# Where the turned-back mix of a fused attention and expert kernel lies in PSUM, and what the mix then waits for

## The chip, the cores and the metric
The kernel runs on one core of a Trainium2 chip. The metric is the time of one execution on the device, in microseconds (us). Five engines of the core work side by side, each through its own queue in its own order: TensorE (PE; its weight loads are listed as PEld), VectorE (DVE), ScalarE (ACT), GpSimd (POOL) and SyncE (SP), which issues most DMAs. They wait for one another by semaphores. TensorE writes only to PSUM, which has 8 banks of 512 float32 values per partition.

## The reference, cut to what matters
Windowed attention (4 batches, 8 heads, 576 tokens, head width 64) is followed by a layer of 8 experts with top-1 routing.

```python
scores = scale * np.matmul(q, k.transpose(0, 1, 3, 2))
mask = (rel >= 0) & (rel < 128)
scores = np.where(mask, scores + bias[None], -1000000000.0)   # bias = -slope * |rel|
attn = np.exp(scores - np.max(scores, axis=-1, keepdims=True))
attn = attn / (np.sum(attn, axis=-1, keepdims=True) + 1e-09)
x = np.matmul(attn, v)                    # then (tokens, 8 heads * 64)
...
logits = x @ w_gate                       # 2304 tokens, 8 experts
expert_idx = np.argmax(logits, axis=1)
...                                       # each token goes to its place in its expert
h = np.maximum(np.einsum('ecd,edf->ecf', disp, w1), 0.0)
y = np.einsum('ecf,efd->ecd', h, w2)
out[i] = gate_w[i] * y[expert_idx[i], pos[i]]
```

## The kernel before, in words
The attention takes roughly the first 135 us, the experts the rest. The attention goes over 18 units of 128 tokens, 9 for each of two spans of batches. A unit is worked on in two steps, four heads (a quad) each, so `batch(0)` and `batch(1)` have 18 steps (`kk`) each. The order of every engine is written out by hand, and several steps are in flight at once:

- PE, in `batch` at step kk: transposes of the q or k rows of a later unit (L1282); transposes of the probabilities of step kk (`turn_probs`, L1324); `turn_back` for step kk-1 (L1354), which multiplies the transposed mix `mixT` by `eye_wg`, an identity beside the gate weights, and so gives 128 columns of x and 16 columns of partial logits for each of two chunks; the scores of step kk+2 (`score`, L1316); and the mix of step kk (`mix`, L1343), first with `v_rows`, then, except in joint units, with `v_step`.
- DVE at step kk: for odd kk the copy of the transposed keys (L930) and the inverse of the sums (L936, L938); `normalise` for step kk-1, which reads what `turn_back` wrote (L949 makes `x_sb`, L955 makes `gate_part` and adds to `back_kept`); then `pick` (L907) and `bias_minimum` (L920) on the scores of step kk+2, the latter adding to `biased`; and, in the last batch, the routing of the first 14 units in pieces (L974 to L1023).
- ACT: copies the mix to `mixT` (L755), the transposed probabilities to `probsT` (L769), and takes the exponentials of step kk+1 (L743).
- POOL: `keep_later` (L624) makes the second half of `probsT` for the mix with `v_step`; `step_v` (L605) makes `v_step`; in steps 4 to 19 of the 36 it also splits weights of the first expert (L616, L617).

PSUM before: banks 0 to 3 are the scores, two (odd = 0 and 1) for even steps and two for odd ones; bank 4 has the transposed probabilities, banks 5 and 6 the mix (`mixT_ps`, 128 columns of each), bank 7 the transposed q and k rows. The output of `turn_back` lies in the score bank of its step's parity with odd = 0. So `turn_back` of step kk-1 waits until DVE has read the first scores of step kk+1 in it (`biased`), and `score` of step kk+2 waits until DVE has read the turned-back mix of step kk-2 (`back_kept`).

In the last batch three pieces of routing on PE stand between `turn_back` and `score`, and write to bank 6: the counts at kk = 4 and kk = 13 (`early_counts`, L1365 and L1360), and at kk = 10 (`FIRST_INVERTED`) nine matmuls of one column (L1436). At kk = 16 and 17 there is no later score, and the mix follows `turn_back` at once.

Of the kernel before, what the change touches and what calls it, by code (L numbers as in the profile page):

```python
# [28 lines left out]
P = 128  # L29
# [5 lines left out]
def attention_moe(nc, q, k, v, w_gate, w1, w2, capacity, out):  # L35
    B, H, S, DH = q.shape
    D, E = w_gate.shape
# [5 lines left out]
    SPANS = B // 2  # L43
    UNITS = SPANS * TI
    STEPS = 2 * TI
# [9 lines left out]
    PAIR = P + 2 * E  # L55
    EARLY = UNITS - FULL
    GROUPS = [(0, EARLY - FULL - 1), (EARLY - FULL - 1, EARLY), (EARLY, UNITS)]
    BY_DVE = UNITS - 2
    FIRST_ROUTED = (0, 2 * FULL + 1)
    FIRST_INVERTED = 2 * FULL + 2  # L60
# [21 lines left out]
    def landed(u):  # L82

        return 16 * sum(len(pieces(m)) for m in range(u % RING, u + 1, RING))
# [5 lines left out]
    with ctx:  # L90
# [11 lines left out]
        def sem(name):  # L102
            return ctx.enter_context(nc.semaphore(name))

        ps = ctx.enter_context(nc.psum_tensor("ps", [P, 8, 512], F32))
# [1 line left out]
        scores_ps = lambda par, odd: ps[:, 2 * par + odd, :]  # L107
        probsT_ps = ps[:, 4, :]
        mixT_ps = ps[:, 5:7, 0:P]
        early_ranks_ps = lambda n: ps[:, 6, 2 * P:2 * P + E * (GROUPS[n][1] - GROUPS[n][0])]  # L110
        turn_ps = ps[:, 7, :]
        back_ps = lambda par: ps[:, 2 * par, 0:2 * PAIR].rearrange("p (c n) -> p c n", c=2)

        first_inverse_ps = ps[:, 6, 2 * P:2 * P + 1]
        late_ranks_ps = ps[:, 4, 0:(FULL + 1) * E]
        inverse_ps = ps[:, 7, 0:COLS]

# [166 lines left out]
        biased = sem("biased")  # L284
# [7 lines left out]
        back_kept = sem("back_kept")  # L292
# [57 lines left out]
        def head(quad, n):  # L350

            return QUAD * quad + [0, 2, 1, 3][n]
# [923 lines left out]
        def _(pe):  # L1276
# [8 lines left out]
            def turn_q(b, i, bank=turn_ps):  # L1285
                u = b * TI + i
                pe.wait_ge(q_landed[u % RING], landed(u))
                turn(q_rows, u, q_turned, bank)

            def turn_k(b, i, bank=turn_ps):  # L1290
                u = b * TI + i
                pe.wait_ge(k_landed[u % RING], landed(u))
                turn(k_rows, u, k_turned, bank)
# [27 lines left out]
            def turn_probs(b, kk, odd):  # L1321
                pe.wait_ge(probs_ready, b * 2 * STEPS + 2 * kk + odd + 1)
                for n in range(2):
                    last = te.transpose(probsT_ps[:, P * (2 * odd + n):P * (2 * odd + n) + P], probs[:, kk % 2, 2 * odd + n, :],  # L1324
                                        ident[:, :])
                last.then_inc(probs_turned, 1)

            def mix(b, kk):

                i, quad = divmod(kk, 2)  # L1330
                u = b * TI + i
                values = [v_rows[:, u % RING, :]] + ([v_step[:, u % 2, :]] if i > 0 else [])
                if quad == 0:
                    pe.wait_ge(v_landed[u % RING], landed(u))
                pe.wait_ge(probsT_whole, b * STEPS + kk + 1)
                for part, left in enumerate(values):
                    if part == 1:
                        pe.wait_ge(v_stepped, b * (TI - 1) + i)
                        pe.wait_ge(probsT_later, b * (STEPS - 2) + kk - 1)
                    for n in range(2):  # L1340
                        for odd in range(2):
                            h = head(quad, 2 * odd + n)
                            last = te.matmul(mixT_ps[DH * odd:DH * odd + DH, n, :], left[:, DH * h:DH * h + DH],  # L1343
                                             probsT[:, part, 2 * odd + n, :],
                                             start=(part == 0), stop=(part == len(values) - 1))
                last.then_inc(mixed, 1)

            def turn_back(b, kk):

                i, quad = divmod(kk, 2)  # L1350
                pe.wait_ge(biased, min(b * 2 * STEPS + 2 * (kk + 2) + 1, SPANS * 2 * STEPS))
                pe.wait_ge(mixT_ready, b * STEPS + kk + 1)
                for c in range(2):
                    last = te.matmul(back_ps(kk % 2)[:, c, :], mixT[:, c, :], eye_wg[:, 2 * quad + c, :],  # L1354
                                     start=True, stop=True)
                last.then_inc(turned_back, 1)
# [22 lines left out]
            def early_counts(n):  # L1379

                lo, hi = GROUPS[n]
                dst = early_ranks_ps(n)
                own_units(dst, lo, hi, True)
                for u in range(lo):
                    count(dst, lo, (lo, hi), ones_b[:, :], onehot[:, u, :])
                count_joint(dst, lo)
                if n == 0:
                    count(dst, lo, (lo + 1 + FULL, hi), ones_b[:, :], onehot[:, lo, :])
                    count_chain(dst, lo, lo + 1, hi - 2, hi)
                else:  # L1390
                    count_chain(dst, lo, lo + 1, hi - 2, hi)
                return count(dst, lo, (hi - 1, hi), ones_b[:, :], onehot[:, hi - 2, :], stop=True)
# [11 lines left out]
            def batch(b, first=False, last=False):  # L1404
                for kk in range(STEPS):
                    i, quad = divmod(kk, 2)
                    turns = not (last and i + 2 >= TI)
                    tb, ti = b + (i + 2) // TI, (i + 2) % TI
                    if turns and quad == 0:
                        if not (first and kk == 0):  # L1410
                            pe.wait_ge(kT_ready, tb * TI + ti)
                        turn_q(tb, ti)
                    if turns and quad == 1:
                        pe.wait_ge(qT_ready, tb * TI + ti + 1)
                        turn_k(tb, ti)
                    if last and kk == STEPS - 4:

                        pe.wait_ge(kT_ready, UNITS)
                        pe.wait_ge(first_landed, 16)
                        for c in range(DC):  # L1420
                            ins = te.transpose(turn_ps[:, c * P:(c + 1) * P], first_rows[:, c * P:(c + 1) * P],
                                               ident[:, :])
                        ins.then_inc(first_turned, 1)
                    turn_probs(b, kk, 0)
                    turn_probs(b, kk, 1)
                    if first and kk == 1:
                        pe.wait_ge(wg_landed, 48)
                    if not (first and kk == 0):
                        turn_back(b + (kk - 1) // STEPS, (kk - 1) % STEPS)
                    if last and kk == FIRST_INVERTED:  # L1430

                        lo, hi = GROUPS[0]
                        pe.wait_ge(tiles_placed, hi)
                        pe.wait_ge(onehots_ready, hi)
                        for u in range(lo, hi):
                            ins = te.matmul(first_inverse_ps, in_tile[:, u, :], in_column[:, u, 0:1],  # L1436
                                            start=(u == lo), stop=(u == hi - 1))
                        ins.then_inc(first_inverted, 1)
                    if last and kk in (4, FIRST_ROUTED[1] + 4):

                        n = 0 if kk == 4 else 1
                        pe.wait_ge(onehot_ready, n + 1)
                        early_counts(n).then_inc(ranked, 1)
                    if not (last and kk + 2 >= STEPS):
                        if not first or kk >= 2:
                            pe.wait_ge(back_kept, b * STEPS + kk - 1)
                        score(b + (kk + 2) // STEPS, (kk + 2) % STEPS)
                    if last and kk == FIRST_INVERTED:
                        pe.wait_ge(first_kept, 1)
                    if last and kk in (4, FIRST_ROUTED[1] + 4):  # L1450
                        pe.wait_ge(early_kept, 1 if kk == 4 else 3)
                    mix(b, kk)

            pe.wait_ge(ident_done, 1)
# [13 lines left out]
            turn_k(0, 1, ps[:, 6, :])  # L1468
            score(0, 1)
            batch(0, first=True)  # L1470
            pe.wait_ge(consts_done, CONSTS)
            batch(1, last=True)
# [125 lines left out]
            pe.wait_ge(back_kept, SPANS * STEPS - 1)  # L1598
            first_tile_chunks(0, range(1))
            turn_back(1, STEPS - 1)  # L1600
            first_tile_chunks(0, range(1, DC)).then_inc(first_hidden_done, 1)
            pe.wait_ge(onehots_ready, EARLY)
# [33 lines left out]
            with pe.If(rest > 0):  # L1636
                with pe.Fori(0, TABLE) as extra_tile:
                    with pe.If(extra_tile < rest):
                        n = pe.snap(extra_tile + E)
# [27 lines left out]
```

## Time and profile before

| | |
|---|---|
| median of 3 runs | 388.97 us (388.69 to 389.12) |
| the profiled execution | 388.75 us, of which the span is 387.0 us |
| mean granted TensorE clock | 0.992 of full speed |
| PE busy | 370.0 us (96%), 2978 matmuls |
| PE weight loads busy | 318.8 us (82%) |
| DVE busy | 252.1 us (65%) |
| ACT busy | 202.2 us (52%) |
| POOL busy | 145.1 us (37%) |

The span is from the first to the last instruction of the profiled execution; 1.75 us of its time lie outside. The busy shares are means over stages with different limits. In a timeline a row gives the start, the time from the first start to the last end, the engine, line and operation, the tiles, and in square brackets how long the engine had sat idle and what ended that. Matmuls overlap, so the time in a PE row reaches into the next row; the start of the next weight load (PEld) says when PE went on. The table is from the page of the profile; the rows below are from its other views.

### The profile page before, as it was taken

Reading aid. Unit: us, or ns where it says so; the run is one execution under the profiler, and the core shown is the slowest. Engines: PE = TensorE matmul, PEld = TensorE weight load, DVE = VectorE, ACT = ScalarE, POOL = GpSimd, SP = SyncE. Lnnn points to the kernel's source line nnn. Section 1 sums busy time; section 2 is a strip of 40 time slices with the busy share of each in tenths; the row PEclk is TensorE's granted clock in tenths of the full one; section 3 lists DMA queues with packets and bytes.
Section 4 is the critical chain, followed back from the end, with each engine's and each line's share of the span. In section 5 each row is a group of like instructions: output and inputs, shape, how many; then the busy total and the mean of one; then the engine's idle time right before and its main releaser. Section 6 shows DMA issues by size and latency. Waiting matters only on the chain.

```text
span 387.0 us, 8491 instructions
## 1 busy us (share of the span) xinstructions
PE 370.0 (96%) x2978; PEld 318.8 (82%) x2978; DVE 252.1 (65%) x798; ACT 202.2 (52%) x535; POOL 145.1 (37%) x192
## 2 busy tenths in 40 slices
PE   7999999998999998999999999999999999999990
PEld 6787778876877677989989989988989998989980
DVE  6788677799978763767966547556777775542120
ACT  2978878887777612664635424444637644411100
POOL 7558989945643342423042043034033240011011
PEclk9999999999999999999999999999999999999996
DMA  8999999999851111687687365664776666001001
GB/s 163 202 320 204 226 227 232 256 257 218 187 85 56 55 29 56 205 256 257 197 268 229 117 200 179 171 180 169 241 257 232 191 221 209 2 28 45 3 25 51
DMA packets 81326, 64.90 MB, mean 168 GB/s; under 512 B 63982, under 2 KB 63982, under 8 KB 81264
## 3 DMA queue, kind: packets, MB, share of 16 engines
q1 hardware_dynamic: 73600, 52.19, 51.0%
q0 software_dynamic: 3840, 11.03, 8.6%
q10 hardware_dynamic: 3824, 0.80, 1.2%
q8 instruction: 46, 0.75, 0.9%
q14 instruction: 16, 0.13, 0.1%
HBM read 54.56 MB, written 11.02 MB: 169 GB/s over the span
## 4 chain that ended last, share of the span: by engine, by line
PE 78%; POOL 10%; DVE 5%; issue 2%; DMA 2%; ACT 1%; SPq 1%; DVEq 0%; POOLq 0%
PE ps L1485 59%; PE ps L1343 4%; PE ps L1316 4%; POOL weights_sb L617 4%; PE ps L1354 3%; PE ps L1282 2%; PE ps L1478 2%; PE ps L1324 2%; DMA q_rows<-in_q 2%; POOL probsT L624 2%; POOL v_step L605 2%; POOL weights_sb L616 2%; DVE ps L907 1%; DVE probs L920 1%; PE ps L1400 0%
## 5 line engine op out<-in xcount | busy, mean ns | idle before, releaser
L1485 PE MATMUL ps<-weights_sb,hiddenT 128*128 128x512 f32 x480 | 118.5, 393 | 0.0
L1485 PE MATMUL ps<-rowsT_hi,weights_sb 128*128 128x256 f32 (+2 forms) x512 | 115.0, 303 | 1.0 <-DVE rowsT_lo L1163 1.0
L1485 PEld LDWEIGHTS ps<-weights_sb,hiddenT 128*128 128x128 f32 x480 | 87.6, 188 | 16.6 <-DVE hiddenT L1182 0.2
L857 ACT ACTIVATE hiddenT<-ps 128x384 fp32r<-128x384 f32 (+1 forms) x64 | 30.6, 478 | 111.8 <-PE ps L1485 111.6
L1485 PEld LDWEIGHTS ps<-rowsT_hi,weights_sb 128*128 128x128 f32 x512 | 85.8, 188 | 2.6 <-issue 1.4
L1190 DVE TENSOR_TENSOR weights_sb<-raw,weights_sb 128x1024 fp32r<-128x1024 f32 x56 | 68.4, 1222 | 17.1 <-ACT weights_sb L845 16.9
L1485 PE MATMUL ps<-rowsT_lo,weights_sb 128*128 128x256 f32 (+2 forms) x256 | 76.7, 300 | 0.0
L1182 DVE SCALAR_TENSOR_TENSOR hiddenT<-ps,hiddenT 128x384 fp32r<-128x384 f32 (+1 forms) x64 | 34.5, 539 | 56.0 <-ACT hiddenT L857 55.8
L845 ACT ACTIVATE weights_sb<-raw 128x1024 fp32r<-128x1024 f32 x56 | 58.9, 1052 | 0.0
L682 POOL DMA_INDIRECT gathered<-x_rows,src_row x21 | 23.1, 1098 | 91.9 <-DVE weight_now L1176 87.3
L743 ACT ACTIVATE probs<-probs,mins 128x128 f32<-128x128 f32 x144 | 55.6, 392 | 0.6 <-DVE mins L920 0.4
L696 POOL DMA_INDIRECT out<-y_sb,dst_row x21 | 24.0, 1144 | 80.0 <-DVE y_sb L1196 76.4
L1485 PEld LDWEIGHTS ps<-rowsT_lo,weights_sb 128*128 128x128 f32 x256 | 48.1, 188 | 1.2
L624 POOL TENSOR_SCALAR_AFFINE_SELECT probsT<-probsT 128x512 f32<-128x512 f32 x32 | 20.4, 636 | 42.0 <-ACT probsT L769 40.5
L1316 PE MATMUL ps<-kT,qT 64*64 64x192 f32 (+3 forms) x480 | 28.8, 332 | 0.0
L743 ACT ACTIVATION_READ_ACCUMULATOR probs<-probs,mins 128x1 f32 x144 | 27.7, 192 | 0.0
L1354 PE MATMUL ps<-eye_wg,mixT 128*128 128x144 f32 x144 | 24.2, 291 | 2.6 <-DVE mins L920 2.6
L769 ACT ACTIVATE probsT<-ps 128x512 f32<-128x512 f32 x36 | 21.4, 595 | 10.2 <-PE ps L1324 10.2
L907 DVE COPY_PREDICATED ps<-later,ps 128x256 f32<-128x256 int32 (+1 forms) x64 | 22.1, 391 | 5.2 <-PE ps L1316 5.1
L949 DVE TENSOR_TENSOR x_sb<-ps,inv_sums 128x256 f32<-128x256 f32 x36 | 15.3, 424 | 15.5 <-PE ps L1354 13.6
L1196 DVE TENSOR_SCALAR y_sb<-ps,weight_now 128x512 f32<-128x512 f32 x23 | 16.1, 746 | 14.0 <-PE ps L1485 14.0
L1343 PE MATMUL ps<-probsT,v_rows 128*64 128x128 f32 x288 | 23.7, 285 | 0.3 <-issue 0.2
(175 smaller groups left out, 489.0 us busy)
## 6 DMA issues: line engine op xcount, KB each, us to landing
raw<-in_moe_w SPq DMA_DIRECT2D x64, 512.0 KB, 4.7
q_rows<-in_q SPq DMA_DIRECT2D x16, 256.0 KB, 5.9
v_rows<-in_v SPq DMA_DIRECT2D x16, 256.0 KB, 5.4
x_rows<-x_sb SPq DMA_DIRECT2D x16, 256.0 KB, 4.9
k_rows<-in_k SPq DMA_DIRECT2D x14, 256.0 KB, 6.3
k_rows<-in_k ACTq DMA_DIRECT2D x2, 256.0 KB, 7.0
v_rows<-in_v SPq DMA_DIRECT2D x4, 128.0 KB, 5.8
v_front<-in_v SPq DMA_DIRECT2D x4, 128.0 KB, 6.2
```

Source lines behind the costliest of these rows:

```text
L624: g.affine_select(out=probsT[:, 1, :, :], in_=probsT[:, 0, :, :], compare_op=ALU.is_gt, fill=0.0, base=0, pattern=[[0, QUAD], [-1, P]], ch ...
L696: g.indirect_dma_start(out, bass.IndirectOffsetOnAxis(ap=rows[:, i:i + 1], axis=0), y_sb[:, i, :], None, bounds_check=N - 1, oob_is_err=Fa ...
L743: last = nc.scalar.activation(pr, pr, ACT.Exp, bias=mins[:, kk % 2, n:n + 1], scale=-1.0, accum_out=sums[:, i, h:h + 1])
L845: nc.scalar.activation(weights_sb[:, parity(e), 2 * layer, RAW * j:RAW * (j + 1)], raw[:, j, :], ACT.Copy).then_inc(w_hi[layer], 1)
L857: nc.scalar.activation(hiddenT[0][c % RINGED][:, 0:P * size], hiddenT_ps(c, P * size), ACT.Relu).then_inc(hiddenT_hi, 1)
L907: vec.copy_predicated(both[:, :, 2 * P - earlier[i]:2 * P], later[:, own].bitcast(I32).unsqueeze(1).broadcast_to([P, 2, earlier[i]]), both ...
L1182: vec.scalar_tensor_tensor(out=hiddenT[1][c % RINGED][:, 0:P * size], in0=hiddenT_ps(c, P * size), scalar=0.0, in1=hiddenT[0][c % RINGED][ ...
L1190: vec.tensor_tensor(weights_sb[:, parity(e), 2 * layer + 1, part], raw[:, j, :], weights_sb[:, parity(e), 2 * layer, part].bitcast(F32), A ...
L1316: ins = te.matmul(scores_ps(kk % 2, odd)[rows, 2 * P * n + first:2 * P * n + last], qT[part, u % 2, h // 2, rows], keys, start=True, stop= ...
L1343: last = te.matmul(mixT_ps[DH * odd:DH * odd + DH, n, :], left[:, DH * h:DH * h + DH], probsT[:, part, 2 * odd + n, :], start=(part == 0), ...
L1354: last = te.matmul(back_ps(kk % 2)[:, c, :], mixT[:, c, :], eye_wg[:, 2 * quad + c, :], start=True, stop=True)
L1485: ins = te.matmul(dst, left[a], right[c], start=first and n == 0, stop=last and n == 2)
```

## The change
The output of `turn_back` moves from the scores' bank to banks 5 and 6, one chunk in each, beside the 128 columns of the mix: columns 128 to 271 for one parity and 272 to 415 for the other. The small outputs of the early counts in bank 6 move from column 256 to column 416. Nothing is computed otherwise, and no engine's instructions change their order. The waits do: `turn_back` no longer waits for `biased`; `score` waits for `biased` of step kk, which `turn_probs` of that step implies, and no longer for `back_kept`; `mix` of step kk waits for `back_kept` of step kk-1; and so do the three pieces of routing that write bank 6.

```diff
-        early_ranks_ps = lambda n: ps[:, 6, 2 * P:2 * P + E * (GROUPS[n][1] - GROUPS[n][0])]
+        early_ranks_ps = lambda n: ps[:, 6, P + 2 * PAIR:P + 2 * PAIR + E * (GROUPS[n][1] - GROUPS[n][0])]
...
-        back_ps = lambda par: ps[:, 2 * par, 0:2 * PAIR].rearrange("p (c n) -> p c n", c=2)
+        back_ps = lambda par: ps[:, 5:7, P + PAIR * par:P + PAIR * (par + 1)]
-
-        first_inverse_ps = ps[:, 6, 2 * P:2 * P + 1]
+        first_inverse_ps = ps[:, 6, P + 2 * PAIR:P + 2 * PAIR + 1]
...
             def turn_back(b, kk):
                 i, quad = divmod(kk, 2)
-                pe.wait_ge(biased, min(b * 2 * STEPS + 2 * (kk + 2) + 1, SPANS * 2 * STEPS))
                 pe.wait_ge(mixT_ready, b * STEPS + kk + 1)
...
                         turn_back(b + (kk - 1) // STEPS, (kk - 1) % STEPS)
+                    if last and kk in (4, FIRST_INVERTED, FIRST_ROUTED[1] + 4):
+                        pe.wait_ge(back_kept, b * STEPS + kk)
...
                     if not (last and kk + 2 >= STEPS):
-                        if not first or kk >= 2:
-                            pe.wait_ge(back_kept, b * STEPS + kk - 1)
+                        pe.wait_ge(biased, b * 2 * STEPS + 2 * kk + 2)
                         score(b + (kk + 2) // STEPS, (kk + 2) % STEPS)
...
                         pe.wait_ge(early_kept, 1 if kk == 4 else 3)
+                    pe.wait_ge(back_kept, b * STEPS + kk)
                     mix(b, kk)
```

The waits on PE in an ordinary step with its semaphores in brackets (`v_landed2` is the arrival of a tile of v), first before:

```order
L1354 MATMUL ps<-eye_wg,mixT 128x144 [waits mixT_ready,biased]
L1354 MATMUL ps<-eye_wg,mixT 128x144
L1316 MATMUL ps<-kT,qT 64x192 [waits kT_ready,qT_ready,back_kept]
L1316 MATMUL ps<-kT,qT 64x192 x7
L1343 MATMUL ps<-probsT,v_rows 64x128 [waits probsT_whole,v_landed2]
```

and the same step now:

```order
L1353 MATMUL ps<-eye_wg,mixT 128x144 [waits mixT_ready]
L1353 MATMUL ps<-eye_wg,mixT 128x144
L1316 MATMUL ps<-kT,qT 64x192 [waits kT_ready,qT_ready,biased]
L1316 MATMUL ps<-kT,qT 64x192 x7
L1343 MATMUL ps<-probsT,v_rows 64x128 [waits probsT_whole,v_landed2,back_kept]
```

No instruction has moved; `back_kept` now stands before the mix, with only the scores between it and `turn_back`. On PE at kk = 4 of the last batch, where the counts stand between `turn_back` and the scores, before:

```order
L1354 MATMUL ps<-eye_wg,mixT 128x144 [waits mixT_ready,biased]
L1354 MATMUL ps<-eye_wg,mixT 128x144
L1365 MATMUL ps<-onehot,below 128x72 [waits onehot_ready]
...
L1316 MATMUL ps<-kT,qT 64x192 [waits kT_ready,qT_ready,back_kept]
L1316 MATMUL ps<-kT,qT 64x192 x7
L1343 MATMUL ps<-probsT,v_rows 64x128 [waits probsT_whole,v_landed1,early_kept]
```

and now:

```order
L1353 MATMUL ps<-eye_wg,mixT 128x144 [waits mixT_ready]
L1353 MATMUL ps<-eye_wg,mixT 128x144
L1364 MATMUL ps<-onehot,below 128x72 [waits onehot_ready,back_kept]
...
L1316 MATMUL ps<-kT,qT 64x192 [waits kT_ready,qT_ready,biased]
L1316 MATMUL ps<-kT,qT 64x192 x7
L1343 MATMUL ps<-probsT,v_rows 64x128 [waits v_landed1,probsT_whole,back_kept,early_kept]
```

Here `back_kept` stands directly behind `turn_back`, with nothing on PE between them.

## Rows read from the trace of the kernel before

**Rows 1.** Busy time of each engine in two stretches: us, PE, PEld, DVE, ACT, POOL.
```profile
40.00:60.00 20.00, 20.00 (x261) 15.91 (x254) 15.57 (x84) 15.82 (x63) 17.66 (x22) 1.00 1.01 228
80.00:100.00 20.00, 18.89 (x257) 15.01 (x258) 18.76 (x94) 15.14 (x60) 9.00 (x13) 1.00 1.02 237
```
**Rows 2.** Waits of PEld, 20 to 140 us: total, times, longest.
```profile
PEld ps L1354 <- DVE mins L920: 3.5, 4, 1.3
```
**Rows 3.** Timeline of an ordinary step (kk = 15 of batch 0) and the next turn-back.
```profile
63.34 0.55 PEld L1354 LDWEIGHTS ps<-eye_wg,mixT 128*128 128x128 f32 x4
...
64.59 0.18 DVE L955 TENSOR_TENSOR gate_part<-ps,inv_sums 128x32 f32<-128x32 f32 x1
...
64.84 0.42 PEld L1343 LDWEIGHTS ps<-probsT,v_rows 128*64 128x64 f32 x8 [0.28 <-issue]
...
66.69 0.55 PEld L1354 LDWEIGHTS ps<-eye_wg,mixT 128*128 128x128 f32 x4
```
**Rows 4.** Timeline of the first turn-back's reader and mix (kk = 1 of batch 0).
```profile
16.78 0.42 PEld L1343 LDWEIGHTS ps<-probsT,v_rows 128*64 128x64 f32 x8 [0.23 <-issue]
...
16.98 0.18 DVE L955 TENSOR_TENSOR gate_part<-ps,inv_sums 128x32 f32<-128x32 f32 x1
```
**Rows 5.** Timeline of the last batch, kk = 1 and kk = 3.
```profile
77.86 0.42 PEld L1343 LDWEIGHTS ps<-probsT,v_rows 128*64 128x64 f32 x8 [0.28 <-issue]
...
78.11 0.18 DVE L955 TENSOR_TENSOR gate_part<-ps,inv_sums 128x32 f32<-128x32 f32 x1
...
83.59 0.64 POOL L624 TENSOR_SCALAR_AFFINE_SELECT probsT<-probsT 128x512 f32<-128x512 f32 x1 [2.66 <-ACT probsT L769]
...
83.64 0.60 DVE L936 TENSOR_TENSOR sums_eps<-sums,eps 128x8 f32<-128x8 f32 x1
...
84.12 0.42 PEld L1343 LDWEIGHTS ps<-probsT,v_rows 128*64 128x64 f32 x8 [0.28 <-issue]
...
84.86 0.18 DVE L955 TENSOR_TENSOR gate_part<-ps,inv_sums 128x32 f32<-128x32 f32 x1
```
**Rows 6.** Timeline of the last batch, kk = 4 to 6.
```profile
86.64 0.10 PEld L1365 LDWEIGHTS ps<-onehot,below 128*128 128x128 bf16 x1
...
88.33 0.76 DVE L907 COPY_PREDICATED ps<-later,ps 128x256 f32<-128x256 int32 x2 [0.33 <-PE ps L1316]
...
91.56 0.42 PEld L1343 LDWEIGHTS ps<-probsT,v_rows 128*64 128x64 f32 x8 [0.28 <-issue]
...
93.54 0.18 DVE L955 TENSOR_TENSOR gate_part<-ps,inv_sums 128x32 f32<-128x32 f32 x1
...
94.72 0.08 DVE L920 DVE_READ_ACCUMULATOR2_ANT mins<- 128x1 f32 x1
...
94.85 0.54 PEld L1354 LDWEIGHTS ps<-eye_wg,mixT 128*128 128x128 f32 x4 [1.34 <-DVE mins L920]
```
**Rows 7.** Timeline of the last batch, kk = 10 and 11.
```profile
110.25 0.42 PEld L1343 LDWEIGHTS ps<-probsT,v_rows 128*64 128x64 f32 x8 [0.57 <-issue]
...
110.83 0.76 DVE L907 COPY_PREDICATED ps<-later,ps 128x256 f32<-128x256 int32 x2 [0.63 <-PE ps L1316]
...
113.61 0.42 PEld L1343 LDWEIGHTS ps<-probsT,v_rows 128*64 128x64 f32 x8 [0.28 <-issue]
...
115.27 0.18 DVE L955 TENSOR_TENSOR gate_part<-ps,inv_sums 128x32 f32<-128x32 f32 x1
```
**Rows 8.** Timeline of the last batch, kk = 13 to 15.
```profile
120.41 0.10 PEld L1365 LDWEIGHTS ps<-onehot,below 128*128 128x128 bf16 x1
...
125.41 0.42 PEld L1343 LDWEIGHTS ps<-probsT,v_rows 128*64 128x64 f32 x8 [0.28 <-issue]
...
126.16 0.18 DVE L955 TENSOR_TENSOR gate_part<-ps,inv_sums 128x32 f32<-128x32 f32 x1
...
129.28 0.42 PEld L1343 LDWEIGHTS ps<-probsT,v_rows 128*64 128x64 f32 x8 [0.28 <-issue]
```
**Rows 9.** Timeline of the last batch, kk = 16, where no score follows the turn-back.
```profile
132.12 0.18 DVE L955 TENSOR_TENSOR gate_part<-ps,inv_sums 128x32 f32<-128x32 f32 x1
...
132.41 0.45 PEld L1343 LDWEIGHTS ps<-probsT,v_step 128*64 128x64 f32 x8 [0.26 <-issue]
```

## The prediction
> **What bounds the kernel now.** I read the views in this order: busy time by stretches, the waits, then the timeline of PEld and DVE step by step over the attention. The first says that PE is the busy engine, but not alone: POOL works 17.66 of 20 us in a stretch of batch 0, where it splits weights, and DVE works 18.76 of 20 us in the stretch of the last batch in which it also routes [rows 1]. The waits name the one stall that the change removes: PEld waits for the minima that `turn_back` needs, 3.5 us in four places [rows 2]. All else hangs on one comparison, made at each of the 35 steps with a turn-back: when has DVE finished reading the turned-back mix (the end of `gate_part`), and when did PE start the mix. Before, the mix did not care; now it may not start earlier than that end and the time a semaphore takes. That time is 0.05 us: the minima end at 94.80 and the weight load they release starts at 94.85 [rows 6].
>
> **An ordinary step costs nothing.** `turn_back` starts at 63.34, `gate_part` ends at 64.77, and the mix starts at 64.84 [rows 3]. 64.77 + 0.05 = 64.82, so the scores, which lie between, cover the reading, by 0.02 us here and by 0.06 in the steps of the other parity. The cover is thin. If the wake-up takes 0.05 longer, each such step slips by 0.03, but POOL, the busiest engine beside PE in batch 0, would hide that. Two numbers of these rows serve below: `gate_part` ends 1.43 after the start of the turn-back at best (1.39 where DVE has nothing else to do first), and the next turn-back starts 1.85 after the mix (64.84 to 66.69), 1.46 at kk = 15 of the last batch, where no rows are transposed.
>
> **Batch 0.** At kk = 1 `gate_part` ends at 17.16 and the mix started at 16.78 [rows 4]: +0.43, and PE is then alone on the path. Of the two steps with a short score (kk = 16, 17) the first is off by 0.10, which POOL hides, the second by 0.14. Together +0.57.
>
> **The last batch**, as a ledger of how far PE is behind its old times. DVE is behind with its routing at every second step, and each time the mix must now wait for it; before, PE ran ahead and paid less, one step later, at the minima.
> - kk = 1: `gate_part` ends at 78.29, so the mix starts at 78.34 and not 77.86 [rows 5]: +0.48. At kk = 2 PE's lag covers DVE's.
> - kk = 3: DVE is behind by 0.13 from its pick, and `gate_part` ended at 85.04 against a mix at 84.12 [rows 5]. Plainly shifted it would end at 85.16, the mix at 85.21: +1.09. But `sums_eps` took 0.60 there, ending with POOL's `keep_later` at 84.23 to 84.24, where the same instruction takes 0.15 to 0.16 elsewhere. POOL's instruction follows PE and comes 0.48 later, DVE's 0.13 later, so DVE is now through before POOL begins: 0.45 less, +0.64. The ends are +0.64 and +1.09; I take the lower.
> - kk = 4: the old wait of 0.21 for the minima goes, so the turn-back is at +0.44, 86.61. The counts now wait for its reading: 86.61 + 1.39 + 0.05 = 88.05 and not 86.64 [rows 6]. +1.41. Nothing on PE covers this.
> - kk = 5: DVE's pick waits for the scores behind the counts, and from it (88.33) to the end of `gate_part` (93.72) DVE had no pause: 5.39 us [rows 6]. The pick moves by 1.41 to 89.74, the end to 95.13, the mix from 91.56 to 95.18: +3.62.
> - kk = 6: turn-back at 95.18 + 1.85 = 97.03 and not 94.85 [rows 6]: +2.18. That is what the removed wait of 1.34 gives back.
> - kk = 7 and kk = 9: two waits of the size of kk = 1, `gate_part` 0.28 and 0.36 later than the mix, +0.34 and +0.43 with the wake-up: +2.95.
> - kk = 10: the one-column matmuls wait as the counts did, +0.96 to +3.91; the old wait of the mix for DVE's copy of the first slot, 0.29 of the 0.57 idle [rows 7], goes: +3.62.
> - kk = 11: the pick now follows the scores as in other steps, 0.94 after their start, at 114.00. Before it was at 110.83, some 0.74 later after its scores than elsewhere [rows 7], for which I see no cause; if that stays, 0.74 comes on top. From pick to the end of `gate_part` it was 4.62 (110.83 to 115.45): now 118.62, and the mix at 118.67 and not 113.61 [rows 7]: +5.06. At kk = 12 the removed wait gives back 1.13: +3.93.
> - kk = 13: the counts wait again, 1.00: +4.94 [rows 8]. kk = 14: `gate_part` from 126.34 to 131.28, the mix at 131.33 and not 125.41: +5.92. kk = 15: turn-back 1.46 later, 132.79; DVE's end is 134.28, the mix at 134.33 and not 129.28 [rows 8]: +5.05.
> - kk = 16, 17: the mix follows the turn-back at once, so its first half must wait. It starts at 132.30 + 0.05 = 132.35; the second half, 0.39 behind it, at 132.74 and not 132.41 [rows 9], for it had waited for POOL anyway. Twice 0.35: +5.75.
>
> The score's own removed wait was never the last to end: 0. After the attention nothing waits for a fixed time: PE goes on to the first expert's tile, DVE to the last routing, both shifted by the same amount. Sum: 0.57 + 5.75 = 6.3 on the profiled execution's own 388.75 (span 387.0 and 1.75 around it), or 395.05. That execution is 0.22 below the median of the runs, which makes 395.3; I say 395.2.
>
> **Ends.** Upwards 0.45 (kk = 3) and 0.74 (kk = 11): 7.5, or 396.3. Downwards the 0.57 of batch 0 and about 0.7 of other holds of DVE by POOL (the same pattern at kk = 5, twice) could go: 5.0, or 393.8. Removal alone, with no new wait, would be at the most 3.5.
>
> A page of the Trainium skill says why the 0.60 may shrink: "SBUF — State Buffer", section "SBUF: two separate sides". VectorE and GpSimd share one pair of ports, which is locked for a whole instruction, also against a VectorE operation with two inputs in SBUF; who starts first has it. By this the sum has +0.64 at kk = 3, without it +1.09 and a total of 6.8. The trace agrees: POOL starts at 83.59, DVE at 83.64, and DVE ends 0.01 after POOL.
>
> **Rivals.**
> 1. The waits merely change places: DVE's lag is one debt, paid at the mix where it was paid at the turn-back. For it: the stalls are at the same steps. Against it: before, PE had a turn-back and half a step of lead, and the counts had no such wait at all. The three bare waits alone are 3 x 0.97 = 2.9, the batch 0 term 0.57, and 3.3 are given back: 0 to +1, 389.0 to 390.0. Chance 5%.
> 2. Faster. The place is the mix of the last batch. If DVE's lag there shrinks because `turn_back` and scores come earlier, `gate_part` ends before the mix in nearly all steps and only the bare waits remain, partly hidden by `early_kept`: -3.5 + 2 = -1.5, 387.5. It decides from the point where DVE ends within 0.8 us of the scores' start; at kk = 5 it ends 2.97 after it, with the engine at 94% [rows 1, 6]. Chance 4%.
> 3. The pauses of PE grow, and the granted clock falls from 2.4 to 1.2 GHz behind them. The longest pause before was 1.34 us and the clock stayed at 1.00 in that stretch [rows 1, 6]; the new one at kk = 5 is about 2.2 (score over at about 93.0, mix at 95.18). If one step of 3.35 us ran at half speed behind each of the three long pauses: +10, 405. Chance 4%. The Trainium skill, "TensorE: Matmul & The Clock Gate", section "HAM oscillation — how this bites in real kernels", names idle gaps between matmuls as what sends the clock down; no pause of this length is in the trace.
> 4. As forecast, but with both upper ends: 396.3 to 397. That is within the forecast's range.
>
> **How the numbers follow.** Forecast and 4 together 87%: 395.2. I take 392.8 to 397.2 as the range; it leaves out the cases 1 to 3 (13%) and a little of the forecast's own spread. A difference of 0.2% (0.8 us) is about what a measurement of this kernel can tell from none. Faster by more: 4%; within: 4%; slower: 92%.
>
> **What would show it.** In the profile after: PEld no longer waits at the turn-back for `mins`, but at L1343 for `gate_part`, most at kk = 5, 11 and 14, with about 2.5, 1.7 and 1.3 us, the drain of the scores included; PEld waits about 1 us before the counts at kk = 4 and 13 and before the one-column matmuls; batch 0 ends within 1 us of before; the last turn-back is some 6 us later; the expert stage is as long as before. I am wrong if the mixes at kk = 5 and 11 start less than 1.5 us late, if the clock is below 1.00 in the last batch, or if the experts change.

## The result and the profile after

The changed kernel takes 396.81 us in the median of 4 runs (395.04 to 396.96), the kernel before 389.01 us: a ratio of 1.0191 (1.017 to 1.0212; ratios are of the means). The forecast was 395.2 us with a range of 392.8 to 397.2. The profiled execution is the one of 395.04 us, with a span of 393.3 us; the other three lie at 396.81 to 396.96. This gap of 1.8 us within one kernel is taken up below.

From the page after, the busy times and the chain that ended last:

```profile
PE 369.8 (94%) x2978; PEld 319.1 (81%) x2978; DVE 251.6 (64%) x798; ACT 202.0 (51%) x535; POOL 145.2 (37%) x192
PE 83%; DVE 11%; DMA 2%; issue 1%; SPq 1%; POOL 0%; DVEq 0%; ACT 0%; POOLq 0%
```

No engine works longer than before by more than 0.3 us; PE was busy 370.0 us then. DVE now has 11% of the chain. The waits of PEld on DVE's reading from 70 to 145 us (engine, line, releaser: us in total, times, longest):

```profile
PEld ps L1343 <- DVE gate_part L955: 11.9, 16, 2.5
PEld ps L1364 <- DVE gate_part L955: 1.8, 2, 0.9
PEld ps L1437 <- DVE gate_part L955: 0.9, 1, 0.9
```

These answer to [rows 2]: the wait of the turn-back for the minima is gone, and there are 2.7 us of bare waits ahead of the counts and the one-column matmuls, and 11.9 at the mix. Of the latter 0.28 a time is the drain of the scores, which an ordinary step had before too. Such a step (kk = 15 of batch 0) after, from the timelines of PEld and DVE:

```profile
63.98 0.55 PEld L1353 LDWEIGHTS ps<-eye_wg,mixT 128*128 128x128 f32 x4
...
65.22 0.18 DVE L955 TENSOR_TENSOR gate_part<-ps,inv_sums 128x32 f32<-128x32 f32 x1
...
65.48 0.42 PEld L1343 LDWEIGHTS ps<-probsT,v_rows 128*64 128x64 f32 x8 [0.28 <-DVE gate_part L955]
```

From turn-back to mix it is 1.50 us, as in [rows 3]: the wait is named for DVE now, but costs nothing. Where DVE is late it costs. First kk = 1 of batch 0, which answers to [rows 4], then kk = 3 to 6 of the last batch, for [rows 5, 6]:

```profile
17.45 0.42 PEld L1343 LDWEIGHTS ps<-probsT,v_rows 128*64 128x64 f32 x8 [0.67 <-DVE gate_part L955]
...
84.43 0.15 DVE L936 TENSOR_TENSOR sums_eps<-sums,eps 128x8 f32<-128x8 f32 x1
...
84.72 0.63 POOL L624 TENSOR_SCALAR_AFFINE_SELECT probsT<-probsT 128x512 f32<-128x512 f32 x1 [2.66 <-ACT probsT L769]
...
88.72 0.10 PEld L1364 LDWEIGHTS ps<-onehot,below 128*128 128x128 bf16 x1 [0.90 <-DVE gate_part L955]
...
95.50 0.18 DVE L955 TENSOR_TENSOR gate_part<-ps,inv_sums 128x32 f32<-128x32 f32 x1
...
95.74 0.42 PEld L1343 LDWEIGHTS ps<-probsT,v_rows 128*64 128x64 f32 x8 [2.48 <-DVE gate_part L955]
...
97.59 0.55 PEld L1353 LDWEIGHTS ps<-eye_wg,mixT 128*128 128x128 f32 x4
```

Where PE waits longer than the drain, the mix starts 0.05 or 0.06 us after `gate_part` ends. Then kk = 10 and 11, for [rows 7], and the second half of the last mix (kk = 17):

```profile
114.44 0.76 DVE L907 COPY_PREDICATED ps<-later,ps 128x256 f32<-128x256 int32 x2 [0.67 <-PE ps L1316]
...
119.39 0.42 PEld L1343 LDWEIGHTS ps<-probsT,v_rows 128*64 128x64 f32 x8 [2.00 <-DVE gate_part L955]
...
141.47 0.47 PEld L1343 LDWEIGHTS ps<-probsT,v_step 128*64 128x64 f32 x8
```

and the same last row in the kernel before:

```profile
135.14 0.45 PEld L1343 LDWEIGHTS ps<-probsT,v_step 128*64 128x64 f32 x8 [0.35 <-issue]
```

The row is 6.3 us later, and the span has 251.8 or 251.9 us behind it in both kernels: all 6.3 us lie in the attention. For the experiments I use one length besides the run times: from the mix of kk = 17 of batch 0 to the mix of kk = 17 of the last batch, by the timeline of PEld. It leaves out when the first tiles arrive, which moves all later rows by up to 0.8 us from run to run, and it leaves out batch 0. Only the clock stands in the way of it, and where it does I say so.

| kernel | runs, median us | last 18 steps, us |
|---|---|---|
| before | 389.0 to 389.5 in five series | 62.79 |
| changed | 396.81 | 68.72 |
| changed, again | 394.84 | 68.70 |
| pauses filled | 395.36 | 68.75 |
| old place in the last batch | 389.20 | 62.22 |
| counts first | 393.92 | 67.04 |
| DVE delayed ahead of normalise, changed / before | 396.15 / 389.92 | 69.08 / 63.27 |
| DVE delayed inside normalise | 397.78 | 70.48 |
| keys made later, changed / before | 394.27 / 389.38 | 67.51 / 62.86 |
| key copy on ACT, changed / before | 394.03 / 389.03 | 68.54 (1.6 of it the clock) / 62.15 |
| longer pause | 397.91 | 72.46 (2.9 of it the clock) |

### The profile page after: what moved, and what is told of

It reads as the page before. It is cut to its first block, busy times and chain, and to the rows that moved or that the text cites. A ratio compares the mean times of both kernels' runs of the same rounds, so it can differ in the third digit from the quotient of the medians.

```text
span 393.3 us, 8479 instructions
## 1 busy us (share of the span) xinstructions
PE 369.8 (94%) x2978; PEld 319.1 (81%) x2978; DVE 251.6 (64%) x798; ACT 202.0 (51%) x535; POOL 145.2 (37%) x192
## 4 chain that ended last, share of the span: by engine, by line
PE 83%; DVE 11%; DMA 2%; issue 1%; SPq 1%; POOL 0%; DVEq 0%; ACT 0%; POOLq 0%
PE ps L1486 58%; PE ps L1343 7%; PE ps L1316 4%; PE ps L1282 4%; PE ps L1353 3%; PE ps L1324 3%; DMA q_rows<-in_q 2%; PE ps L1479 2%; DVE x_sb L949 2%; DVE probs L920 2%; DVE kT L930 1%; DVE ps L907 1%; DVE sums_eps L936 1%; DVE gate_part L955 1%; DVE inv_sums L938 0%
## 5 line engine op out<-in xcount | busy, mean ns | idle before, releaser
L1343 PEld LDWEIGHTS ps<-probsT,v_rows 128*64 128x64 f32 x288 | 15.0, 136 | 17.9 <-DVE gate_part L955 16.8
```

## Experiments

### The loss is in the last batch
Batch 0 with the new place and waits, the last batch with the old ones:

```diff
+        OLD = (1,)
+        def back_ps(par, b):
+            if b in OLD:
+                return ps[:, 2 * par, 0:2 * PAIR].rearrange("p (c n) -> p c n", c=2)
+            return ps[:, 5:7, P + PAIR * par:P + PAIR * (par + 1)]
...
+                if b in OLD:
+                    pe.wait_ge(biased, min(b * 2 * STEPS + 2 * (kk + 2) + 1, SPANS * 2 * STEPS))
...
+                    if (b * STEPS + kk - 1) // STEPS not in OLD:
                         pe.wait_ge(back_kept, b * STEPS + kk)
```

> New place of the turned-back mix in batch 0, old place and old waits in the last batch. Forecast theory: the loss is in the last batch, so only the 0.6 us of kk = 1 and kk = 17 of batch 0 stay: 389.6 us (389.3 to 389.9). Rival (the thin cover of 0.02 to 0.06 us in the ordinary steps is not enough, or the mix with three waits is slow to issue): 18 steps lose 0.05 or more each, 390.5 us or more.

389.20 us, ratio 0.9989 (0.997 to 1.0009) to the kernel before in the same series: no difference that can be measured, and a little below the 389.3 to 389.9 expected. The waits of PEld from 20 to 76 us in it:

```profile
PEld ps L1347 <- DVE gate_part L959: 4.8, 17, 0.3
```

17 waits of at most 0.3 us, which is the drain of the scores. The thin cover of the ordinary step holds. The delay of batch 0 is there too, but it does not stay: in the two profiles the last 18 steps take 62.22 us against 62.79, and by the timeline of PEld the 0.57 comes back at kk = 4, 10 and 12 of the last batch (0.18, 0.19 and 0.19). So with the old waits behind it the loss of batch 0 costs nothing; in the changed kernel it adds to the rest.

### The bare waits
The three pieces of routing ahead of the turn-back, behind `mixT_ready` in place of `back_kept`:

```diff
-                    if not (first and kk == 0):
-                        turn_back(b + (kk - 1) // STEPS, (kk - 1) % STEPS)
                     if last and kk in (4, FIRST_INVERTED, FIRST_ROUTED[1] + 4):
-                        pe.wait_ge(back_kept, b * STEPS + kk)
+                        pe.wait_ge(mixT_ready, b * STEPS + kk)
...                    # the one-column matmuls and the counts
+                    if not (first and kk == 0):
+                        turn_back(b + (kk - 1) // STEPS, (kk - 1) % STEPS)
```

> The changed kernel with the counts (kk = 4, 13) and the one-column matmuls (kk = 10) ahead of the turn-back instead of behind it, where they need not wait for DVE's reading. Forecast theory: the turn-back comes 0.75, 0.42 and 0.84 later, but the bare waits of 0.9 each go, so the mix behind is 0.65, 0.65 and 0.68 earlier: 2.0 us faster than the changed kernel, 393.0 in the faster of its two modes, 394.8 in the slower. Rival (DVE's lag sets everything in the last batch, and the bare waits lie beside it): under 0.5 us faster.

393.92 us against 394.84 of the changed kernel in the same series, 0.9 less, and 1.7 us less in the 18 steps (67.04 against 68.70). The 18 steps are nearer to the 2.0 expected than to the rival's 0.5; the run times, which spread over 1.6 us here, lie between the two. Where the rest is, the timeline of PEld at kk = 4 says:

```profile
87.41 0.10 PEld L1364 LDWEIGHTS ps<-onehot,below 128*128 128x128 bf16 x1
...
88.05 0.54 PEld L1353 LDWEIGHTS ps<-eye_wg,mixT 128*128 128x128 f32 x4
...
89.93 0.42 PEld L1343 LDWEIGHTS ps<-probsT,v_rows 128*64 128x64 f32 x8 [0.66 <-DVE own_rank L994]
```

The counts no longer wait, but DVE reads them only after `normalise`, and the mix, which writes the same bank, waits for that: 0.66 with the drain. It is the cover of the scores again, now too short for two readings.

### DVE delayed by a known amount
A memset of 448 columns (0.43 us in the trace) ahead of `normalise` at kk = 2, 6, 8 and 12, in the changed kernel and in the one before:

```diff
+                    if last and kk in (2, 6, 8, 12):
+                        vec.memset(dosed[:, :], 0.0)
                     if not (first and kk == 0):
                         normalise(b + (kk - 1) // STEPS, (kk - 1) % STEPS)
```

> The changed kernel with one idle DVE instruction (a memset of 448 columns, some 0.3 to 0.6 us, its length is in the trace) ahead of normalise at kk = 2, 6, 8 and 12 of the last batch, ordinary steps in which gate_part ends 0.06 to 0.11 us before the mix would start anyway. Forecast theory (the scores cover the reading with next to nothing to spare): each mix starts later by the length of the memset less 0.05 or so, unless DVE was idle before; the lag stays with PE, except where DVE's own lag of the next step (kk = 3, 7, 9) covers it. With 0.45 us: 0.7 to 1.6 us slower. Rival (the mix has slack that the trace does not show): within 0.3 us.

> The kernel before with the same four DVE instructions. Forecast theory: at the steps after them the turn-back's minima are ready early enough (0.1 to 0.5 us of slack), so within 0.4 us of the kernel before. Rival (DVE is the bound of the whole last batch, in both kernels): as much slower as the changed kernel gets.

The run times do not decide here: the changed kernel's 396.15 is 1.3 above the 394.84 of another series, but the start of the 18 steps is itself 0.8 later, and the kernel before has a ratio of 0.9998 (0.9974 to 1.0023). By the 18 steps both expectations failed. The changed kernel lost 0.38 us, less than the 0.7 expected at the least, and the kernel before 0.48, more than the 0.4 expected at the most. In the changed kernel DVE stands idle ahead of `normalise` at kk = 6, 8 and 12, waiting for the late PE (0.83, 0.68 and 1.05 us), and the memset of 0.43 ran in that idle time. So the dose was in the wrong place, and the run does not speak on the wait itself. The next puts it between the two readings of `normalise`:

```diff
+                if b == 1 and kk + 1 in (2, 6, 8, 12):
+                    vec.memset(dosed[:, :], 0.0)
                 vec.tensor_tensor(
                     gate_part[:, own, :]...
```

> The changed kernel with the 0.43 us memset inside normalise, between its two readings, at kk = 2, 6, 8 and 12 of the last batch, so that no idle time of DVE ahead of it can take it in, as it did in the runs with the memset in front. Forecast theory (the mix starts 0.05 us after the end of gate_part): the mixes of these four steps start 0.32 to 0.37 us later (0.43 less the spare 0.06 to 0.11), 1.4 us in sum, of which the lag of DVE at kk = 3, 7 and 9 gives nothing back, as it comes later by as much: 1.0 to 1.5 us slower than the changed kernel's 394.8. Rival: within 0.3 us.

Kernel with the memset inside `normalise`, timelines of DVE and PEld at kk = 6:

```profile
100.06 0.43 DVE L957 MEMSET dosed<- 128x448 f32 x1
100.41 0.13 DVE L958 TENSOR_TENSOR gate_part<-ps,inv_sums 128x32 f32<-128x32 f32 x1
...
100.59 0.42 PEld L1346 LDWEIGHTS ps<-probsT,v_rows 128*64 128x64 f32 x8 [0.65 <-DVE gate_part L958]
```

The idle time at the mix is 0.65 and not 0.28: 0.37 more from a dose of 0.43, as expected, and likewise at the three other steps (0.67, 0.64 and 0.64). Against the changed kernel run again, the mixes after the four are later by 0.39, 0.37, 0.36 and 0.36, which stays to the end. The 18 steps are 1.78 longer; the last 0.3 is at kk = 1, where GpSimd held DVE longer in this execution. The run times (396.34 to 398.31) rose by 2.9 against the other series, more than the 1.0 to 1.5 expected. For the profiled execution (397.50 against 394.85) the reason is not the clock, which is at 1.00 all through its last batch: 1.78 are in the 18 steps, and 0.75 lie ahead of them, where the first tiles came later and kk = 1 of batch 0 took longer. For the other three runs it is open.

### Less for DVE to do ahead of `normalise`
First the keys: `rank_and_weigh` cut in two, the later part a step later, and POOL's `in_column` with it.

```diff
                     if last and since == 4:
                         dve.wait_ge(early_kept, 1 if n == 0 else 3)
-                        rank_and_weigh(n, lo, hi)
+                        weigh_gates(n, lo, hi)
+                    if last and since == 5:
+                        make_keys(lo, hi)        # past, key, within
```

> The changed kernel with DVE's rank_and_weigh cut in two: the part that makes keys (past, key, within: 1.0 us with its hold at kk = 4, 0.4 at kk = 13) runs one step later, behind the minima of kk = 5 and kk = 14, and GpSimd's in_column starts one step later. Forecast theory (each mix waits for what DVE does ahead of normalise): the pause at kk = 5 shrinks from 2.5 to 1.5 us and that of kk = 14 from 1.3 to 0.9; half of it may come back at kk = 6 and 7, so 0.5 to 1.4 us faster than the changed kernel. Rival (DVE's whole work sets the pace, its order does not matter): within 0.3 us.

> The kernel before with the same cut. Forecast theory: the stall of 1.34 us of the turn-back at kk = 6 shrinks by up to 1.0, since the minima of step 7 come earlier, and the minima of step 8 come later by as much and may stall kk = 7: 0.3 to 1.0 us faster than the kernel before. If that holds it beats both kernels. Rival: no change, the work is only moved.

In the changed kernel the pause at kk = 5 shrank as expected, by the timeline of PEld:

```profile
94.47 0.42 PEld L1351 LDWEIGHTS ps<-probsT,v_rows 128*64 128x64 f32 x8 [1.25 <-DVE gate_part L955]
```

At kk = 14 it is 0.67, but 1.18 came up at kk = 15. The sum is 1.2 us less in the 18 steps; 394.27 us. In the kernel before the rival was right: 62.86 against 62.79, ratio 1.0005 (0.999 to 1.0021). Its waits of PEld from 70 to 140 us:

```profile
PEld ps L1362 <- DVE mins L920: 3.3, 6, 1.2
```

3.3 us in six places, where it was 3.5 in four [rows 2]. In this pair the old stalls go by DVE's amount of work over several steps, whatever its order, and the new ones by its order within one step too.

Then the copy of the transposed keys, 0.69 us of DVE at each odd kk, on ACT:

```diff
-                        turned_k(b + (i + 2) // TI, (i + 2) % TI)      # in DVE's batch
...
+                    if quad == 1 and not (last and i + 2 >= TI):       # in ACT's batch, behind copy_mix
+                        turned_k(b + (i + 2) // TI, (i + 2) % TI)
```

> The kernel before with the copy of the transposed keys (0.69 us on DVE at each odd kk) moved to ACT, behind the copy of the mix. Forecast theory (the old stalls of the turn-back are DVE's lag in the last batch): the stalls of 1.34, 1.09 and 0.16 us shrink by up to 0.6 each; 1.0 to 2.0 us faster than the kernel before, which would beat both kernels. Rival 1: ACT, with 0.3 to 0.5 us to spare in an odd step, delays the probabilities and takes it back: no gain. Rival 2: as in the cut of rank_and_weigh, work only moves: no gain.

> The changed kernel with the same move. Forecast theory (the mix of each odd step waits for what DVE does ahead of normalise): the pauses at kk = 1, 3, 5, 7, 9 and 11 shrink by 0.6 or to nothing: 0.3 + 0.2 + 0.6 + 0.3 + 0.4 + 0.6, with kk = 1 of batch 0 some 2.5 to 3 us faster than the changed kernel, 392 us, more than the kernel before gains. Rival: the same gain as in the kernel before, since only DVE's whole work counts.

The kernel before took 389.03 against 389.49 us in its series, ratio 0.9986 (0.997 to 1.0002): less than the 1.0 expected, and not told apart from no change. Its last 18 steps are 0.6 us shorter, and its batch 0, from the first mix on, 0.3 longer. It is the fastest version I have, by a difference that is not certain; nothing here beats the kernel before clearly. In the changed kernel the pauses at kk = 1, 3, 7, 9 and 11 went from 0.62, 0.46, 0.61, 0.69 and 1.99 to 0.28, 0.28, 0.28, 0.28 and 1.44, in sum 1.8 us. Less the 1.6 us of clock (below), the 18 steps are 1.7 shorter: more than the kernel before gained, less than the 2.5 to 3 expected. The pause at kk = 5 did not shrink (2.54). The copy's time there was taken by another wait, as the timelines of DVE and POOL of this variant show:

```profile
92.33 0.65 DVE L1022 SCALAR_TENSOR_TENSOR key<-best,past 128x9 f32<-128x9 f32 x1
...
93.20 1.01 DVE L944 TENSOR_TENSOR sums_eps<-sums,eps 128x8 f32<-128x8 f32 x1
...
92.92 1.27 POOL L605 TENSOR_TENSOR v_step<-v_rows 128x512 f32<-128x512 f32 x1
```

`sums_eps`, 0.15 us in most steps and 0.40 at this one in the changed kernel, came earlier, met POOL's `v_step` (to 94.19) and ended 0.02 behind it. Without the copy it could start 0.6 us earlier, and it took 0.61 longer than in the changed kernel. The Trainium skill, "SBUF — State Buffer", section "SBUF: two separate sides", says that whoever starts first keeps the shared ports for the whole instruction. The trace agrees, with 0.86 us above the 0.15 in this one instruction.

### The gap of 1.8 us within one kernel


> The changed kernel once more. Of its four runs one took 395.0 us and three 396.8 to 397.0, with a granted clock of 0.993 against 0.990. Theory A (the long pauses of PE at kk = 5 and 11 let the granted clock fall in some executions): a profile at 396.8 shows a stretch of the attention at half clock behind one of these pauses, a profile at 395.0 none. Theory B (the difference is in when GpSimd and VectorE hold each other, by where the arrival of the first tiles falls): the profile at 396.8 has the clock at 1.00 all through and the added time in one step of the last batch.

The second series had no run at 396.8 (394.45 to 395.68), so this run says nothing for A or B. But the profile of the changed kernel with the key copy on ACT caught the event. Its stretches (us, then busy times of PE, PEld, DVE, ACT, POOL, then the granted clock, DMA share and GB/s):

```profile
93.00:96.00 3.00, 0.94 (x16) 0.85 (x16) 2.78 (x10) 1.09 (x6) 2.45 (x3) 0.98 0.88 212
96.00:99.00 3.00, 3.00 (x16) 2.58 (x12) 0.96 (x8) 1.78 (x5) 0.13 (x1) 0.50 0.96 204
99.00:102.00 3.00, 3.00 (x42) 2.46 (x42) 2.69 (x15) 2.02 (x10) 1.74 (x3) 0.95 1.13 258
```

Behind PE's pause of 2.54 us at kk = 5 the granted clock is 0.50, or 1.2 GHz, for about a step. Turn-back and mix of kk = 6 come 1.6 us later by it than they would. To make that certain rather than likely, I lengthened the pause with a memset of 960 columns ahead of `normalise` at kk = 5 alone:

```diff
+                    if last and kk in (5,):
+                        vec.memset(dosed[:, :], 0.0)      # dosed is 960 columns wide
```

> The changed kernel with one idle memset of 960 columns on DVE, 0.9 us by the 0.43 us of 448 columns, ahead of normalise at kk = 5 of the last batch, where DVE has no idle time, so that PE's pause there grows from 2.5 to 3.4 us. Theory of the clock (the mode 1.8 us slower is the granted clock falling behind this pause in some executions, as one profile of the variant with the key copy on ACT shows): all or nearly all runs have it, and the profile shows about 3.4 us at half clock from about 96 us on, so 394.8 + 0.9 + 1.6 = 397.3 us. Rival (the mode has another cause): 395.7 us in most runs and a clock of 1.00 there.

The stretches of that kernel, in the same columns:

```profile
93.00:96.00 3.00, 0.78 (x16) 0.41 (x16) 2.61 (x7) 1.95 (x10) 2.83 (x4) 1.00 1.00 217
96.00:99.00 3.00, 2.27 (x18) 1.94 (x19) 2.63 (x15) 0.25 (x1) 0.30 (x1) 0.53 0.96 231
99.00:102.00 3.00, 3.00 (x20) 2.65 (x22) 0.32 (x1) 2.09 (x8) 0.69 (x2) 0.50 1.23 250
```

Its timeline of PEld, the mix of kk = 5 and the turn-back of kk = 6:

```profile
96.73 0.72 PEld L1346 LDWEIGHTS ps<-probsT,v_rows 128*64 128x64 f32 x8 [3.31 <-DVE gate_part L956]
...
100.19 1.03 PEld L1356 LDWEIGHTS ps<-eye_wg,mixT 128*128 128x128 f32 x4
```

The pause is 3.31 us, and the clock is at half right behind it, longer than in the other case. From this mix to the next it is 6.25 us (96.73 to 102.98), where an ordinary step takes 3.35: 2.9 for the clock. Of the four runs one took 395.84, which is the changed kernel's 395.0 and the memset; two lie 1.9 and 2.2 above that and the profiled one 3.3 above. The median is 0.6 above the 397.3 expected. So the clock can fall behind this pause too and need not. In the two executions whose traces show it, the longer pause has the longer stretch at half clock; two traces do not make that a rule, nor do four runs show that a longer pause makes the fall more frequent.

The other way round, the pauses filled with transposes that nothing reads:

```diff
+            FILLED = {5: 18, 11: 13, 14: 6}
...
+                    if last and kk in FILLED:
+                        pe.wait_ge(biased, b * 2 * STEPS + 2 * (kk + 2))
+                        for _ in range(FILLED[kk]):
+                            te.transpose(ps[:, 2 * ((kk + 1) % 2), 0:P], ident[:, :], ident[:, :])
                     pe.wait_ge(back_kept, b * STEPS + kk)
```

> The changed kernel, with 18, 13 and 6 idle transposes on PE (into a score bank that DVE has read) in the pauses before the mixes of kk = 5, 11 and 14 of the last batch. At 0.11 us each they take 2.0, 1.4 and 0.7 us, less than the pauses of 2.5, 2.0 and 1.3. Theory A (clock): all runs at 395.0 us, within 0.3. Theory B (not the clock): the runs lie at 395.0 and 396.8 as they do without the transposes. If PE's pauses were not pauses at all, the kernel would be 4 us slower.

By the timeline of PEld of that kernel:

```profile
93.82 1.95 PEld L1456 LDWEIGHTS ps<-ident 128*128 128x128 f32 x18 [0.28 <-issue]
96.04 0.42 PEld L1343 LDWEIGHTS ps<-probsT,v_rows 128*64 128x64 f32 x8 [0.27 <-DVE gate_part L955]
```

All four runs lie at 395.22 to 395.52, and the 18 steps take 68.75 us against 68.70 without. So the pauses were idle time in full: 37 extra transposes, 4 us of PE, cost nothing there. The median is 0.5 above that of the unfilled kernel in the same series, and the profiled execution enters the 18 steps 0.6 later, ahead of any transpose. That no run is at 396.8 agrees with the clock theory but does not prove it, since the unfilled kernel had none in this series either; a gain from the filling is not shown. What is shown: the clock fell behind a pause of 2.54 us in one execution and of 3.31 us in another, both at kk = 5, at 1.6 and 2.9 us. Behind the pause of 2.48 us it stayed at 1.00 in five profiled executions: of the changed kernel in both series, of the counts first, and of the changed kernel with DVE delayed ahead of and inside `normalise`. Not shown, since no trace caught it, is that the three runs of the unchanged version at 396.8 are this event; the size of the gap speaks for it. Their mean granted clock, 0.989 to 0.990 against 0.993, says little, since the kernel before has runs at 0.990 too (one of 389.02 us).

## Why the prediction was right, point by point

The figures are delays of PE against the kernel before, for the last batch less the 0.78 with which it is entered (0.56 of batch 0 and 0.22 by which all of the run started later).

| term | forecast | measured |
|---|---|---|
| kk = 1 of batch 0, and all of batch 0 | 0.43, 0.57 | 0.45, 0.56 |
| ordinary step | 0 | 0 |
| kk = 1 | 0.48 | 0.34 |
| kk = 3 | 0.64 (or 1.09) | 0.53 |
| kk = 5, the mix | 3.62 | 3.40 |
| kk = 6, the turn-back | 2.18 | 1.96 |
| kk = 10, the mix | 3.62 | 3.29 |
| kk = 11 | 5.06 (or 5.80) | 5.00 |
| kk = 12, the turn-back | 3.93 | 3.86 |
| kk = 14, kk = 15 | 5.92, 5.05 | 5.76, 4.96 |
| kk = 17, second half of the mix | 5.75 | 5.55 |
| after the attention | 0 | 0 |
| sum of the terms | 6.3 | 6.1 |
| start of all of the run | 0 | 0.2 |
| span | 6.3 | 6.3 |

- **The size.** The span grew by 6.3 us as forecast, but 0.2 of that is the later start, which the forecast did not have and which differs from run to run. The terms add up to 6.1, so that 395.04 meets 395.05 to the hundredth is luck. The median of the runs was 1.6 above the forecast of 395.2 and within its range; in the second series it was 394.84.
- **The comparison of `gate_part` with the mix** was the right thing to read. The wake-up of 0.05 us and the cover of 0.02 us in the ordinary step both held, and the inner dose moved the mix by its length less the spare time.
- **kk = 3.** `sums_eps` took 0.15 us, through at 84.58 before POOL began at 84.72. The lower end was right, and the trace agrees with the rule on the shared ports.
- **kk = 1** was 0.14 too dear: POOL held DVE for less there (`sums_eps` 0.44, not 0.58). The later terms up to kk = 10 fall short by 0.11 to 0.33; only the part from kk = 1 is traced here.
- **kk = 11.** The pick came 0.94 after its scores, without the unexplained 0.74. It came 0.33 earlier than forecast, with PE. But one of DVE's small instructions between the pick and `normalise` (`first_src_i`, 0.48 and not 0.16) took 0.32 more, so the mix came within 0.06 of its 5.06 by two errors of opposite sign, and its pause is 2.00 and not the 1.7 forecast. Why the pick of the kernel before was late stays open.
- **The removed wait** gave back 1.44 and 1.14 (forecast 1.44 and 1.13) at kk = 6 and 12, so rival 1, a mere exchange of places, falls: the waits at the mix (2.48 and 2.00) are larger than those at the turn-back were (1.34 and 1.09). My reason is that PE's lead over DVE was a step and is now only the scores.
- **Rival 3, the clock,** is what I mis-sized, in chance and in price. I gave it 4% and 10 us, one step at half speed behind each of three pauses. Two traces of variants show it behind the pause of kk = 5, at 1.6 and 2.9 us, and none behind kk = 11 or 14. It is the likely reason that the median is 1.6 above the forecast, but no trace of the unchanged version shows it. "TensorE: Matmul & The Clock Gate" of the Trainium skill, section "HAM oscillation — how this bites in real kernels", warns of idle gaps between matmuls. The trace of the longer pause agrees: the clock is at 0.53 and 0.50 behind it.

## What to carry to other kernels

Before a buffer is moved next to another, compare for each step when the reader of the one ends and when the writer of the other starts; that one difference, with the wake-up, gave nearly every term here. A wait moved close behind its cause has only the work in between as cover (here 0.8 us of scores), and any other work that stands ahead of the reader on its engine is then paid in full at the waiting engine. Put the independent pieces ahead of the cause, as in the run with the counts first, which took 1.7 us off the 18 steps. A pause of PE can cost more than its length, as the longer pause shows; idle work in it was free here, but whether it keeps the clock up is not shown.

## What the runs showed of the hardware that I had not expected

- Pauses of PE of 2.54 and 3.31 us were followed by a granted clock of 0.50, where one of 1.34 us before and those of 2.48 us in five traces were not: 1.6 and 2.9 us lost. By the run times (395.84 against 397.74 to 399.09 with the longer pause) the same kernel seems to do it in one execution and not in another.
- A small instruction of DVE with two inputs in SBUF (`sums_eps`, 8 columns) took from 0.15 to 1.25 us (the latter with the keys made later, at kk = 1 of batch 0), by where it fell beside POOL's instructions. Moving 0.6 us of work off DVE gained nothing at kk = 5 for that reason.
- 18 transposes in a pause of 2.5 us, whose results nobody reads, left the mix where it was.
